# Output layer of a two-stage feed-forward kernel: its three passes taken over the three output blocks in turn, the low activations last

## The chip, the cores and the metric

One core of a Trainium2 chip runs the whole kernel in one launch. The metric is the device time of one execution in microseconds (us), the median of several runs. Before the change three runs gave 842.54, 845.31 and 846.46 us, so the median is 845.31 us.

## The reference, cut to what matters

Three layers stand behind one another. The first is a recurrence with complex decay over 768 steps for 2 x 8 heads of width 48. The change does not touch it. The second and the third are feed-forward layers over 1536 tokens of width 384:

```python
h = x @ w_in                                   # 384 -> 2048
g = np.maximum(h, 0.0) + np.log1p(np.exp(-np.abs(h)))
x = g @ w_out                                  # 2048 -> 384

p = domain_probs / (domain_probs.sum(-1, keepdims=True) + 1e-09)
for e in range(E):                             # 4 experts, 384 -> 1024 -> 384
    h = np.maximum(x @ w1[e], 0.0)
    out += p[:, e:e + 1] * (h @ w2[e])
```

## The kernel before, in words

The recurrence takes the first 234 us of the span. After it come six stages of one form, the rest of the span. A stage holds 1024 hidden rows: two stages make the second layer (`st` 0 and 1, softplus), and one stage makes each of the four experts (`st` 2 to 5, relu). In each stage three token blocks of 512 tokens (`tb`) pass through. The first of them is written out, the other two run in a loop.

In a token block the 1024 hidden rows are eight row blocks of 128. The loop in `token_block` of the tensor engine (L939) goes over them. For row block `i` it first makes the hidden layer (`hidden`, L915) into one of four banks `h_bank`: 3 chunks of the input width, three passes each, nine matmuls. Then it makes the output layer (`outputs`, L932) of the row block that lies three behind (`LAG = 3`): for each of the three output blocks `j` of 128 columns, each in a bank of its own of `o_bank`, three passes, nine matmuls again. I call nine such matmuls a step. The eight row blocks add up in `o_bank`; the first (`f == 0`) opens the sum.

A product is made of three passes because weights and activations are split into a high and a low half (`wh`, `wl`; `gh`, `gl`). `three` (L909) issues low weights with high activations (L911), high weights with low activations (L912), and high weights with high activations (L913), into the same bank one behind the other. So every matmul's line is that of the helper.

Who makes what the output step needs: ScalarE writes the high half `gh` (L796 in the softplus stages, L811 in the others) and counts up `g_hi`. VectorE then subtracts it and writes the low half `gl` (L845, L888), and counts up `g_ready`. In the softplus stages VectorE first sets the sign bit (L833), ScalarE takes exp and log (L787, L791), VectorE adds the relu (L839). VectorE does this for row blocks `f`, `f-1` and `f-2` in one turn (L873 to L892), and in the turn of `f == 2` it then empties the three banks of the token block before (`end_block`, L848, with L859, L861 or L863; each copy counts up `o_read`). In stage 0 a reciprocal (L866) follows these copies. ScalarE's and VectorE's orders are fixed by the program, and the semaphores alone tie the engines together.

Before the output step the tensor engine waits for `g_ready` (L950), and in the step of `f == 0` for `o_read` too, ahead of each output block (L953). The last matmul of the step counts up `o_done`, for which ScalarE waits before it writes the same `gh` buffer again, and VectorE before it empties the banks. GpSimd splits the weights of the next stage into halves (L137, L140) from pieces that SP loads, and the tensor engine waits for all of them at the start of a stage (L942). After the loops nine matmuls for each output block are left, in a loop of their own (L959).

Of the kernel before, what the change touches and what calls it, by code (L numbers as in the profile page):

```python
# [22 lines left out]
P = 128  # L23
# [8 lines left out]
KC = DM // P  # L32
FS = 1024
NF = FS // P
NE = 4
LAG = 3
# [17 lines left out]
def build(nc, qn, kn, vn, ar, ai, consts, dp, weights, out):  # L54
    with ExitStack() as ctx:
        def sb(name, shape, dt=F32, stack=ctx):
            return stack.enter_context(nc.sbuf_tensor(name, shape, dt))

        def sem(name):
            return ctx.enter_context(nc.semaphore(name))  # L60
# [4 lines left out]
        wh = [sb("wh0", [P, WCOLS], F32R)]  # L65
        wl = [sb("wl0", [P, WCOLS], F32R)]
# [33 lines left out]
        NH = 4  # L100
        acc = sb("acc", [P, KC, TOK])
        gh = sb("gh", [P, NH, TB], F32R)
        gl = sb("gl", [P, NH, TB], F32R)
# [12 lines left out]
        def first_of(w):  # L116
            return w[:, 0:KC * FS].rearrange("p (k f) -> p k f", k=KC)

        def second_of(w):
            return w[:, KC * FS:WCOLS].rearrange("p (f d) -> p f d", f=NF)  # L120
# [55 lines left out]
        with ExitStack() as ps:  # L176
# [5 lines left out]
            @block.sync  # L182
            def _(sy):
                def load(t, src, c, s, name):
                    sy.dma_start(t[:, s, :], src[bass.ds(c, 1), :, :]).then_inc(done[f"{name}{s}"], 16)

                def period(i, s, which):
                    squares, decays, phases, scores, outputs = which
                    if squares:
                        wait(sy, "neg", i)  # L190
                        load(t_ar, ar, i + 1, 1 - s, "ld_ar")
                        wait(sy, "tan", i)
                        load(t_ai, ai, i + 1, 1 - s, "ld_ai")
                    if decays:

                        if not isinstance(i, int) or i > 1:
                            sy.wait_ge(w_used, i - 1)
                        sy.dma_start(stg[:, s, :], weights[0, :, bass.ds(i * PIECE, PIECE)]
                                     ).then_inc(first_w[s], 16)
                    if phases:  # L200
                        wait(sy, "q_im", i - 2)
                        wait(sy, "q_re", i - 2)
                        load(t_q, qn, i - 1, 1 - s, "ld_q")
                        wait(sy, "k_im", i - 2)
                        load(t_k, kn, i - 1, 1 - s, "ld_k")
                    if phases:

                        wait(sy, "exp_l", i)
                        sy.dma_start(ends[:, bass.ds(i - 1, 1), :], t2[LAST:LAST + 1, 1 - s, :].unsqueeze(1)
                                     ).then_inc(done[f"ends{1 - s}"], 16)  # L210
                    if scores:
                        wait(sy, "kv", i - 3)
                        load(t_v, vn, i - 2, s, "ld_v")

                load(t_ar, ar, 0, 0, "ld_ar")
                load(t_ai, ai, 0, 0, "ld_ai")
                sy.dma_start(cst[:], consts).then_inc(loaded_c, 16)
                pipeline(sy, period)
# [470 lines left out]
        e_in, e_exp, e_log, g_hi = sem("e_in"), sem("e_exp"), sem("e_log"), sem("g_hi")  # L689
        g_ready, o_done, o_read = sem("g_ready"), sem("o_done"), sem("o_read")  # L690
# [5 lines left out]
        with ExitStack() as ps:  # L696
            h_bank = [ps.enter_context(nc.psum_tensor(f"h_bank{i}", [P, TB], F32)) for i in range(NH)]
            o_bank = ps.enter_context(nc.psum_tensor("o_bank", [P, KC, TB], F32))
            block = ps.enter_context(nc.Block())

            def tok_of(tb):
                return bass.ds(tb * TB, TB)

            def token_blocks(eng, token_block):


                for st in range(NST):
                    token_block(st, 0, (st - 1, NTB - 1) if st else None)
                    with eng.Fori(1, NTB) as tb:
                        token_block(st, tb, (st, tb - 1))  # L710
# [196 lines left out]
            @block.tensor  # L907
            def _(pe):
                def three(dst, wt_h, wt_l, in_h, in_l, start, stop):  # L909

                    pe.matmul(dst, wt_l, in_h, start=start, stop=False)  # L911
                    pe.matmul(dst, wt_h, in_l, start=False, stop=False)  # L912
                    return pe.matmul(dst, wt_h, in_h, start=False, stop=stop)  # L913

                def hidden(st, tb, i):  # L915

                    k = (tb + st * NTB) * NF + i
                    h1, l1 = first_of(wh[st % 2]), first_of(wl[st % 2])
                    cs = slice(i * P, (i + 1) * P)

                    if st < NS1:
                        pe.wait_ge(h_read, k + 1)
                    elif st == NS1 and isinstance(tb, int) and i < NH:
                        pe.wait_ge(h_read, k + 1)
                    else:
                        pe.wait_ge(g_ready, k + 1)
                    for c in range(KC):
                        mm = three(h_bank[i % NH][:], h1[:, c, cs], l1[:, c, cs], xh[:, c, tok_of(tb)],
                                   xl[:, c, tok_of(tb)], c == 0, c == KC - 1)
                    mm.then_inc(h_ready, 1)  # L930

                def outputs(st, f, j):  # L932

                    h2, l2 = second_of(wh[st % 2]), second_of(wl[st % 2])
                    cs = slice(j * P, (j + 1) * P)
                    return three(o_bank[:, j, :], h2[:, f, cs], l2[:, f, cs], gh[:, f % NH, :],
                                 gl[:, f % NH, :], f == 0, f == NF - 1)

                def token_block(st, tb, before):  # L939
                    n = tb + st * NTB  # L940
                    if isinstance(tb, int):
                        pe.wait_ge(w_used, (st + 1) * PIECES)  # L942
                    if st == NS1:
                        pe.wait_ge(x_ready, tb + 1)
                    for i in range(NF):
                        hidden(st, tb, i)
                        if i < LAG and not before:
                            continue
                        f = (i - LAG) % NF
                        pe.wait_ge(g_ready, n * NF + i - LAG + NH + 1)  # L950
                        for j in range(KC):
                            if f == 0:
                                pe.wait_ge(o_read, n * KC + j + 1)  # L953
                            mm = outputs(st if i >= LAG else before[0], f, j)
                        mm.then_inc(o_done, 1)

                token_blocks(pe, token_block)

                for j in range(KC):  # L959
                    for f in range(NF - LAG, NF):  # L960
                        if j == 0:
                            pe.wait_ge(g_ready, (NST * NTB - 1) * NF + f + NH + 1)
                        mm = outputs(NST - 1, f, j)
                    mm.then_inc(last_done, 1)
# [44 lines left out]
```

## Time and profile before

| what | value |
|---|---|
| runs, median | 842.54, 845.31, 846.46 us; 845.31 us |
| profiled execution, first to last instruction (span) | 843.7 us |
| profiled execution, its whole time | not on the page; the median lies 1.6 us above the span |
| tensor engine, matmuls (PE) | 780.1 us busy, 92% |
| tensor engine, weight loads (PEld) | 645.7 us, 77% |
| VectorE, GpSimd, ScalarE | 49%, 40%, 34% |
| mean granted clock of the tensor engine | 0.935 |

The matmuls overlap in the records: one of 0.39 us is followed by the next 0.23 us after its start. So busy shares say little, and the distance from start to start says how fast the engine goes. Idle time before a matmul is counted in the profile from the modelled end of the matmul ahead of it, so it comes out smaller than the delay of the start.

### The profile page before, as it was taken

What the parts mean: (1) busy time and instruction counts of PE and PEld (TensorE: products, weight loads), DVE (VectorE), ACT (ScalarE), POOL (GpSimd) and SP (SyncE); (2) the same over time, 40 slices, a digit from 0 to 9 for tenths busy, and PEclk for the clock granted to TensorE, in tenths of its full rate; (3) what the DMA queues carried; (4) which work ended last, traced back from release to release, by engine and by line L of the source; (5) the groups of instructions that cost most, each with busy time, mean ns of one, the idle gap of its engine ahead of it and who ended that gap; (6) DMA issues with size and microseconds to landing.
All of it is one profiled execution on the core that took longest, in us unless ns stands there. A gap on an engine that the chain in (4) does not pass through costs nothing.

```text
span 843.7 us, 10450 instructions
## 1 busy us (share of the span) xinstructions
PE 780.1 (92%) x3636; PEld 645.7 (77%) x3636; DVE 411.5 (49%) x624; ACT 290.2 (34%) x487; POOL 339.6 (40%) x275
## 2 busy tenths in 40 slices
PE   1489887899889999999999999999999999999998
PEld 0288776788878787788888888888888888788886
DVE  4998999997435765746553212212122122121222
ACT  5676566754244435345532111111111111111110
POOL 2665655572157333580005154262462452520210
PEclk9976778775789999999999999999999999999999
DMA  3213211320041111130001020120110101000111
GB/s 102 64 60 103 75 59 59 92 88 20 1 152 51 50 50 50 50 102 12 0 0 51 1 62 24 38 63 14 50 43 27 56 26 37 12 13 0 50 35 52
DMA packets 22627, 39.94 MB, mean 47 GB/s; under 512 B 2880, under 2 KB 10688, under 8 KB 22592
## 3 DMA queue, kind: packets, MB, share of 16 engines
q1 hardware_dynamic: 20768, 33.20, 12.9%
q0 software_dynamic: 1824, 6.29, 2.3%
q8 instruction: 20, 0.33, 0.2%
q14 instruction: 15, 0.12, 0.0%
HBM read 37.10 MB, written 2.36 MB: 47 GB/s over the span
## 4 chain that ended last, share of the span: by engine, by line
PE 66%; issue 2%; DVE 2%; POOL 1%; DMA 0%; DVEq 0%; POOLq 0%
PE o_bank L911 11%; PE h_bank L911 11%; PE o_bank L913 11%; PE o_bank L912 11%; PE h_bank L913 11%; PE h_bank L912 11%; POOL wh L137 0%; DVE gl L845 0%; DVE acc L859 0%; DMA dpe<-dp 0%; DVE gf L839 0%; DVE sp L833 0%; DVE yo L863 0%; POOL wl L140 0%; DVE yo L903 0%
## 5 line engine op out<-in xcount | busy, mean ns | idle before, releaser
L888 DVE SCALAR_TENSOR_TENSOR gl<-h_bank,gh 128x512 fp32r<-128x512 f32 x96 | 66.4, 691 | 295.0 <-ACT gh L811 295.0
L911 PE MATMUL h_bank<-xh,wl 128*128 (+1 forms) x432 | 171.9, 398 | 3.6 <-DVE ones L823 3.5
L911 PE MATMUL o_bank<-gh,wl 128*128 128x512 f32 x432 | 170.0, 394 | 3.9 <-DVE gl L845 3.9
L811 ACT ACTIVATE gh<-h_bank 128x512 fp32r<-128x512 f32 x96 | 57.4, 598 | 337.4 <-PE h_bank L913 337.4
L913 PE MATMUL h_bank<-xh,wh 128*128 (+1 forms) x432 | 171.2, 396 | 0.0
L912 PE MATMUL h_bank<-xl,wh 128*128 (+1 forms) x432 | 170.3, 394 | 0.0
L913 PE MATMUL o_bank<-gh,wh 128*128 128x512 f32 x432 | 168.9, 391 | 0.0
L912 PE MATMUL o_bank<-gl,wh 128*128 128x512 f32 x432 | 168.8, 391 | 0.0
L140 POOL TENSOR_TENSOR wl<-stg,wh 128x512 f32 (+1 forms) x72 | 98.3, 1366 | 9.6 <-POOL wh L137 7.6
L911 PEld LDWEIGHTS o_bank<-gh,wl 128*128 128x128 f32 x432 | 81.1, 188 | 23.7 <-DVE gl L845 5.6
L911 PEld LDWEIGHTS h_bank<-xh,wl 128*128 128x128 f32 x432 | 81.7, 189 | 22.7 <-issue 3.9
L137 POOL TENSOR_TENSOR wh<-stg,unit 128x512 f32 (+1 forms) x72 | 82.1, 1141 | 37.5 <-DMA stg<-weights 20.2
L913 PEld LDWEIGHTS h_bank<-xh,wh 128*128 128x128 f32 x432 | 81.5, 189 | 19.9
L912 PEld LDWEIGHTS h_bank<-xl,wh 128*128 128x128 f32 x432 | 81.7, 189 | 18.9
L913 PEld LDWEIGHTS o_bank<-gh,wh 128*128 128x128 f32 x432 | 81.1, 188 | 18.4
L912 PEld LDWEIGHTS o_bank<-gl,wh 128*128 128x128 f32 x432 | 81.1, 188 | 18.2
L744 POOL TENSOR_TENSOR acc<-yo,acc 128x1536 f32 (+1 forms) x8 | 28.1, 3512 | 141.0 <-DVE yo L863 141.0
L833 DVE TENSOR_SCALAR sp<-h_bank 128x512 uint32<-128x512 uint32 x48 | 32.9, 686 | 81.9 <-PE h_bank L913 81.9
L787 ACT ACTIVATE sp<-sp 128x512 f32<-128x512 f32 x48 | 30.4, 632 | 107.3 <-DVE sp L833 107.2
L759 POOL TENSOR_TENSOR share<-dpe,rs 128x512 f32<-128x512 f32 x12 | 15.4, 1285 | 105.9 <-DVE acc L861 71.1
L845 DVE TENSOR_TENSOR gl<-gf,gh 128x512 fp32r<-128x512 f32 x48 | 40.1, 835 | 0.1
L508 PEld LDWEIGHTS bank<-qt,kt 96*128 96x128 f32 x192 | 25.4, 210 | 15.7 <-issue 15.2
(101 smaller groups left out, 965.9 us busy)
## 6 DMA issues: line engine op xcount, KB each, us to landing
stg<-weights SPq DMA_DIRECT2D x72, 256.0 KB, 2.6
dpe<-dp POOLq DMA_DIRECT2D x15, 256.0 KB, 3.6
t_ar<-re_rows SPq DMA_DIRECT2D x12, 192.0 KB, 2.4
t_ai<-im_rows SPq DMA_DIRECT2D x12, 192.0 KB, 2.5
t_q<-q_rows SPq DMA_DIRECT2D x12, 192.0 KB, 3.7
t_k<-k_rows SPq DMA_DIRECT2D x12, 192.0 KB, 3.8
t_v<-v_rows SPq DMA_DIRECT2D x12, 192.0 KB, 2.6
yo<-dp POOLq DMA_DIRECT2D x3, 768.0 KB, 4.8
```

The lines of the kernel that those rows point to most:

```text
L137: pool.tensor_tensor(wh[buf][:, cs], stg[:, slot, :], unit[:].broadcast_to([P, PIECE]), ALU.mult).then_inc(w_hi, 1)
L140: pool.tensor_tensor(wl[buf][:, cs], stg[:, slot, :], wh[buf][:, cs].bitcast(F32), ALU.subtract).then_inc(w_used, 1)
L508: mm = pe.matmul(b_tr[hh][:, h * P:(h + 1) * P], kt[:, 4 * hh + h, :], qt[:, 4 * hh + h, :], start=True, stop=True)
L744: pool.tensor_tensor(acc[:, :, tok_of(tb)], yo[:], acc[:, :, tok_of(tb)], ALU.add).then_inc(y_added, 1)
L787: act.activation(sp[:, f % 2, :], sp[:, f % 2, :], ACT.Exp).then_inc(e_exp, 1)
L811: act.activation(gh[:, f % NH, :], h_bank[f % NH][:], ACT.Relu).then_inc(g_hi, 1)
L833: dve.tensor_scalar(sp[:, f % 2, :].bitcast(U32), h_bank[f % NH][:].bitcast(U32), 0x80000000, None, ALU.bitwise_or).then_inc(e_in, 1)
L845: dve.tensor_tensor(gl[:, f % NH, :], gf[:, f % 2, :], gh[:, f % NH, :].bitcast(F32), ALU.subtract).then_inc(g_ready, 1)
L888: dve.scalar_tensor_tensor(gl[:, f % NH, :], h_bank[f % NH][:], 0.0, gh[:, f % NH, :].bitcast(F32), ALU.max, ALU.subtract).then_inc(g_read ...
L911: pe.matmul(dst, wt_l, in_h, start=start, stop=False)
L912: pe.matmul(dst, wt_h, in_l, start=False, stop=False)
L913: return pe.matmul(dst, wt_h, in_h, start=False, stop=stop)
```

## The change

The output step no longer calls `three` for one output block after the other. It runs each pass over the three output blocks: low weights with high activations for `j` = 0, 1, 2, then high weights with high activations, then high weights with low activations. The wait ahead of the step is for `g_hi`; the wait for `g_ready` stands ahead of the third pass. The waits for `o_read` stand ahead of the first three matmuls of the step of `f == 0`. The number of matmuls, their operands and their banks are the same. The steps after the loops keep the old order, by `outputs`.

```diff
-                        pe.wait_ge(g_ready, n * NF + i - LAG + NH + 1)
+                        own = st if i >= LAG else before[0]
+                        h2, l2 = second_of(wh[own % 2]), second_of(wl[own % 2])
+                        g_h, g_l = gh[:, f % NH, :], gl[:, f % NH, :]
+                        pe.wait_ge(g_hi, n * NF + i - LAG + 1)
                         for j in range(KC):
                             if f == 0:
                                 pe.wait_ge(o_read, n * KC + j + 1)
-                            mm = outputs(st if i >= LAG else before[0], f, j)
+                            pe.matmul(o_bank[:, j, :], l2[:, f, j * P:(j + 1) * P], g_h, start=f == 0, stop=False)
+                        for j in range(KC):
+                            pe.matmul(o_bank[:, j, :], h2[:, f, j * P:(j + 1) * P], g_h, start=False, stop=False)
+                        pe.wait_ge(g_ready, n * NF + i - LAG + NH + 1)
+                        for j in range(KC):
+                            mm = pe.matmul(o_bank[:, j, :], h2[:, f, j * P:(j + 1) * P], g_l, start=False,
+                                           stop=f == NF - 1)
                         mm.then_inc(o_done, 1)
```

## Rows read from the trace of the kernel before

**Rows 1.** The page's slices: matmul busy tenths and granted clock in tenths.

```profile
PE   1489887899889999999999999999999999999998
PEclk9976778775789999999999999999999999999999
```

**Rows 2.** The chain that ended last, its shares by engine and line.

```profile
PE o_bank L911 11%; PE h_bank L911 11%; PE o_bank L913 11%; PE o_bank L912 11%; PE h_bank L913 11%; PE h_bank L912 11%; POOL wh L137 0%; DVE gl L845 0%; DVE acc L859 0%; DMA dpe<-dp 0%; DVE gf L839 0%; DVE sp L833 0%; DVE yo L863 0%; POOL wl L140 0%; DVE yo L903 0%
```

**Rows 3.** The page's groups: output matmuls, two weight loads (count, busy, mean, idle).

```profile
L911 PE MATMUL o_bank<-gh,wl 128*128 128x512 f32 x432 | 170.0, 394 | 3.9 <-DVE gl L845 3.9
...
L913 PEld LDWEIGHTS o_bank<-gh,wh 128*128 128x128 f32 x432 | 81.1, 188 | 18.4
L912 PEld LDWEIGHTS o_bank<-gl,wh 128*128 128x128 f32 x432 | 81.1, 188 | 18.2
```

**Rows 4.** The waits: who for whom, us in total, times (and longest).

```profile
PE o_bank L911 <- DVE gl L845: 3.9, 4, 1.5
PEld h_bank L911 <- POOL wl L140: 0.5, 1, 0.5
```

**Rows 5.** The timeline (start us, us), first token block of stage 0.

```profile
242.69 0.61 ACT L796 CAST gh<-gf 128x512 fp32r<-128x512 f32 x1
...
243.91 1.33 DVE L845 TENSOR_TENSOR gl<-gf,gh 128x512 fp32r<-128x512 f32 x1
...
244.32 0.39 PE L913 MATMUL h_bank<-xh,wh 128*128 128x512 f32 x1
...
245.30 0.50 PE L911 MATMUL o_bank<-gh,wl 128*128 128x512 f32 x1 [0.59 <-DVE gl L845]
...
245.64 0.39 PE L912 MATMUL o_bank<-gl,wh 128*128 128x512 f32 x1
```

**Rows 6.** The timeline, second token block of stage 0.

```profile
276.75 0.60 ACT L796 CAST gh<-gf 128x512 fp32r<-128x512 f32 x1
...
282.50 0.40 PE L913 MATMUL h_bank<-xh,wh 128*128 x1
...
283.02 0.68 DVE L845 TENSOR_TENSOR gl<-gf,gh 128x512 fp32r<-128x512 f32 x1
...
283.76 0.50 PE L911 MATMUL o_bank<-gh,wl 128*128 128x512 f32 x1 [0.86 <-DVE gl L845]
...
284.82 0.68 DVE L845 TENSOR_TENSOR gl<-gf,gh 128x512 fp32r<-128x512 f32 x1
```

**Rows 7.** The timeline, third token block of stage 0.

```profile
316.81 0.40 PE L913 MATMUL h_bank<-xh,wh 128*128 x1
...
318.07 0.51 PE L911 MATMUL o_bank<-gh,wl 128*128 128x512 f32 x1 [0.87 <-DVE gl L845]
```

**Rows 8.** The timeline, first token block of stage 1.

```profile
351.27 0.40 PE L913 MATMUL h_bank<-xh,wh 128*128 128x512 f32 x1
...
351.64 1.51 DVE L845 TENSOR_TENSOR gl<-gf,gh 128x512 fp32r<-128x512 f32 x1
...
353.21 0.50 PE L911 MATMUL o_bank<-gh,wl 128*128 128x512 f32 x1 [1.54 <-DVE gl L845]
```

**Rows 9.** The timeline of stage 3: two steps (hidden, output of f = 0), VectorE's emptying.

```profile
579.71 0.39 PE L911 MATMUL h_bank<-xh,wl 128*128 x1
...
580.07 1.89 DVE L863 TENSOR_TENSOR yo<-o_bank,share 128x512 f32<-128x512 f32 x3 [0.90 <-PE o_bank L913]
...
581.81 0.39 PE L911 MATMUL o_bank<-gh,wl 128*128 128x512 f32 x1
...
583.87 0.39 PE L911 MATMUL h_bank<-xh,wl 128*128 x1
```

**Rows 10.** The timeline after the loops: first and tenth matmul of the rest.

```profile
833.54 0.39 PE L911 MATMUL o_bank<-gh,wl 128*128 128x512 f32 x1
...
835.58 0.39 PE L911 MATMUL o_bank<-gh,wl 128*128 128x512 f32 x1
```

**Rows 11.** Windows: busy us and counts by engine, then clock, DMA share, GB/s.

```profile
234.00:239.00 5.00, 5.00 (x12) 3.90 (x13) 0.69 (x1) 1.07 (x2) 2.36 (x3) 0.50 0.65 209
```

## The prediction, made before the changed kernel ran

> **What bounds the kernel now.** I start with the slices of the page. From the twelfth slice on, about 234 us, the matmul row stands at 8 or 9 tenths, and from the thirteenth on the granted clock reads 9, which means 0.9 or more of full speed [rows 1]. So over 600 of the 844 us the tensor engine works nearly without a break, at its upper level of 2.4 GHz. The chain of waits says the same: the six kinds of matmul hold 11% of the span each, and no other line reaches 1% [rows 2]. Next come the waits, which tell what a new order could free. For the low half of the activations (`gl`, L845) the tensor engine waits four times in the whole run, 3.9 us in total, and that wait is the only thing that the group L911 on `o_bank` is held by [rows 3, 4]. One weight load waits 0.5 us for GpSimd's split weights at the start of a stage [rows 4]. Everything else of the 600 us is the pace of the matmuls themselves. It is read from start to start in the timeline: nine hidden matmuls take 579.71 to 581.81, 2.10 us, and nine output matmuls 581.81 to 583.87, 2.06 us, so about 0.23 us each [rows 9]. The change neither adds nor removes a matmul. It can only touch the four waits, and the pace of the output steps.
>
> **The four waits, one by one.** The old order needs `gl` from the second matmul on, and waits for it ahead of the first. The new one needs only `gh` for six matmuls, 6 x 0.23 = 1.38 us, and `gl` from the seventh on.
>
> First wait: the last hidden matmul starts at 244.32, so the output step could start at 244.55. It starts at 245.30, which is 0.75 late, when `gl` is there (243.91 + 1.33 = 245.24). The next matmul follows after 0.34 instead of 0.23, because its weights were not loaded ahead: 0.11 more. `gh` was ready at 242.69 + 0.61 = 243.30 [rows 5]. So the new step starts at 244.55, its third pass would start at 245.93, and `gl` is there 0.69 before. All 0.86 go.
>
> Second wait: the step could start at 282.73 and starts at 283.76, 1.03 late, and I add the same 0.11 for the weights. `gh` of this row block was done at 277.35, long before, because VectorE lost its time with the copies and the reciprocal that stand between two of its turns. `gl` ends at 283.70 [rows 6]. The third pass would start at 284.11, so the wait is gone with 0.41 to spare: 1.14.
>
> Third wait: 317.04 against 318.07, the same pattern one token block later [rows 7]: 1.14.
>
> Fourth wait: 351.50 against 353.21, 1.71, and 0.11: 1.82. Here `gl` ran for 1.51 us, until 353.15 [rows 8]. The third pass would start at 351.50 + 1.38 = 352.88, so 0.33 of the wait stays, now ahead of the third pass, and the 0.11 with it. 1.38 go.
>
> The sum is 0.86 + 1.14 + 1.14 + 1.38 = 4.52 us. The profile's own 3.9 us fits: it counts from the modelled end of the matmul before, 0.39 after its start, so each of its four figures is 0.16 smaller than the delay of the start, and it has not the 0.11 [rows 4, 5].
>
> **What is late next.** After the second wait the next row block's third pass would come at 282.73 + 2.06 + 2.10 + 1.38 = 288.27, and its `gl` is there at 284.82 + 0.68 = 285.50 [rows 6, 9]. So the wait is not handed on. In the stages behind, the tensor engine never waited for `gl` [rows 4], and there all helpers run at its own tact, so an earlier start moves them along. The 0.5 us for the split weights I leave: GpSimd's work of that token block hangs on `o_done` of the block before, and moves with it.
>
> **The waits that are added or moved.** One wait more per step stands ahead of the third pass, 141 times (144 steps less the three of the rest). Queued behind it on the tensor engine are three matmuls and the next hidden step. The low bound of its price is 0; the high bound is the 0.11 of a weight load that didn't go ahead [rows 5], 141 x 0.11 = 15.5 us. The nearest row is the step of `f == 0`: it has three waits more than the others, two of them in its midst, and takes 2.06 us all the same [rows 9]. I take 0, because `gl` is there long before, except in the four places.
>
> The three waits for `o_read` come closer together. The third output block was needed six matmuls after the step's start, and is now needed two after it. VectorE's three copies end at 580.07 + 1.89 = 581.96; the matmul that needs the third bank starts at 581.81 + 0.46 = 582.27, and its weight load one matmul before, at 582.04 [rows 9]. So the cover shrinks to 0.31 us, or 0.08 if the wait holds the weight load. There are 17 such steps. With the cover gone it costs up to 17 x 0.11 = 1.9 us; below nothing it cannot go, as a wait gives nothing back. I take 0.2.
>
> **The pace.** The output bank now changes with each matmul instead of each third, and no two matmuls in turn use the same weights. The trace before has no such step. The nearest rows: 2.06 for the output step as it is, where the bank changes three times; 2.10 for nine matmuls into one bank; 2.04 after the loops, from 833.54 to 835.58, for nine matmuls into one bank with little else going on [rows 9, 10]. That more changes of bank would be dearer doesn't show in them. The bounds are 141 x (2.04 - 2.06) = -2.8 us and 141 x (2.10 - 2.06) = +5.6 us. I take 0, since operands and engines beside it are those of the 2.06.
>
> On the weights, the page counts 432 loads for L912 and 432 for L913, of 188 ns each, so the second matmul with the same weights loads them again today [rows 3]. The Trainium skill ("TensorE: Matmul & The Clock Gate", section Part 2, the steps of a matmul) says that weights may stay in the array over many matmuls, loaded once. By that rule the old order could have saved every second load of `wh` and the new one would lose that; by the rows there is nothing to lose, and the measurement decides.
>
> **The sum.** -4.52 for the waits, +0.2 for `o_read`, 0 for the rest: -4.3 us. The span goes from 843.7 to 839.4. The profiled execution's whole time is not given; the median lies 1.6 above its span, and I carry this over: 845.3 - 4.3 = 841.0 us. That is 0.51% less, just on the 0.5% that a measurement of this kernel can tell from no change (841.1 us), and the three runs before lie 3.9 us apart. So faster and same are about equally likely even where the mechanism is right.
>
> **The rivals.** *The wait within the step breaks the loading ahead.* If a semaphore wait between two matmuls keeps the next weight load from going under the matmul before, each step pays up to 0.11 [rows 5]: 841.0 + 15.5 = 856.5 us, slower than before. It decides from 0.03 us a step, where 141 x 0.03 eats the gain. For it: the wait is new in 141 places. Against: the step with three more waits is no longer [rows 9].
>
> *The output steps go at the pace of the hidden ones*, 2.10: 846.6 us, the gain lost to the order. For it: that pace is in the trace. Against: the operands are those of 2.06. *Or at that of the rest*, 2.04: 838.2 us; against it, the rest has quieter engines beside it [rows 10].
>
> *The time comes back as a later wait*, on `gl` of the next row block or on split weights at a stage's start: about three quarters returned, some 844.3 us. For it: VectorE is late in all these places. Against: 285.50 is 2.8 us before it is needed [rows 6].
>
> *The change does not do what it says*: if `gh` were as late as `gl`, the wait would only change its name and the time stay at 845.3 us. Against: 243.30 and 277.35 are both ahead of the step's start [rows 5, 6].
>
> *The clock falls.* Where the granted clock was 0.50, twelve matmuls took 5.00 us, 0.42 each [rows 11]. If the frequent change of bank made the engine idle briefly and the output steps fell to that level, 141 x 9 x 0.19 = 241 us would come on top: 1082 us. Against: the bank changes already at each third matmul, and the clock stands at 9 to the end [rows 1]. The Trainium skill (the same page, section on a second failure mode, the cycling through output banks) reports such a kernel, whose clock swung between both levels; this trace shows none of it.
>
> **How the numbers follow.** The forecast gets 0.58, with its own range of 839.2 to 842.8 us, and the spread of the runs puts 0.36 of it below 841.1 and 0.22 above. The slow pace gets 0.12, the quick pace 0.09, the returned wait 0.11, the change of name 0.02, the broken loading 0.07, the clock 0.01. Faster is 0.36 + 0.09 = 0.45; same is 0.22 + 0.12 + 0.11 + 0.02 = 0.47; slower is 0.07 + 0.01 = 0.08. The range of 837.8 to 845.4 us takes in the quick pace, the returned wait and half of the slow pace. It leaves out the broken loading, the clock, the rest of the slow pace and the change of name's upper part, some 0.16.
>
> **What would show it.** The waits of the tensor engine for L845 should fall from four to one, ahead of a third pass in the first token block of stage 1, and no wait for L796 should come up. Output steps should last 2.06 us, with the first load of the third pass under the matmul before. The steps of `f == 0` should be as long as the others. The prediction is wrong if the output steps are longer than 2.09 us or shorter than 2.04, if a new wait stands ahead of the third pass in the steady stages, or if the stages of the experts change their length at all.

## The result, and the profile after

The changed kernel takes 0.9938 of the time before, with an interval of 0.9911 to 0.9966; on the 845.31 us of before that is 840.1 us, against a forecast of 841.0. The ratio leaves out runs in a slower state, nine of the changed kernel's twenty among them, while the medians of all twenty of each, 846.38 before and 845.62 after, are only 0.1% apart. So by the ratio the kernel is faster by 0.6%, a little over what can be told from no change; how much of this is the change has to be read from the trace. In a later set of runs the same two kernels stood at 0.9964, 0.9921 to 1.0007: the same direction, but here the interval just reaches 1.

The profiled run of the changed kernel has a span of 848.1 us, longer than the 843.7 before. That is the recurrence, which the change doesn't touch: the first hidden matmul starts at 233.75 in the one and at 243.11 in the other. Therefore I compare the kernels from here on by stretches that begin and end with a matmul. From the first hidden matmul to the last output matmul it was 605.68 us before and is 600.73 now: 4.95 us less, where the prediction had 4.3. The timeline's rows of these two matmuls, before and now:

```profile
233.75 0.77 PE L911 MATMUL h_bank<-xh,wl 128*128 128x512 f32 x1 [3.48 <-DVE ones L823]
...
839.43 0.39 PE L913 MATMUL o_bank<-gh,wh 128*128 128x512 f32 x1
```

```profile
243.11 0.76 PE L911 MATMUL h_bank<-xh,wl 128*128 128x512 f32 x1 [3.48 <-DVE ones L823]
...
843.84 0.39 PE L913 MATMUL o_bank<-gh,wh 128*128 128x512 f32 x1
```

Here are the page's groups of the output matmuls of the changed kernel (line, engine, count, busy and mean; behind the second bar the idle time before them), and after them two lines of its waits (in total, times, longest):

```profile
L957 PE MATMUL o_bank<-gh,wl 128*128 128x512 f32 x423 | 120.1, 392 | 0.0
L959 PE MATMUL o_bank<-gh,wh 128*128 128x512 f32 x423 | 120.1, 392 | 0.0
L962 PE MATMUL o_bank<-gl,wh 128*128 128x512 f32 x423 | 119.6, 391 | 0.2 <-DVE gl L845 0.2
```

```profile
PE o_bank L962 <- DVE gl L845: 0.2, 1, 0.2
...
PEld h_bank L911 <- POOL wl L140: 0.3, 1, 0.3
```

Three of the four waits are gone, and one is left, ahead of the third pass; before it were four with 3.9 us in total [rows 3, 4]. The tensor engine never waits for `gh`. (The busy times of L957 to L962 are smaller than those of before because matmuls of one line now stand together and their overlapping records merge. That is no gain.)

Where the second wait was [rows 6], the timeline of the changed kernel now reads (start, duration, and x3 where three of a kind follow one another):

```profile
290.77 0.40 PE L913 MATMUL h_bank<-xh,wh 128*128 x1
...
291.00 0.85 PE L957 MATMUL o_bank<-gh,wl 128*128 128x512 f32 x3
291.29 0.68 DVE L845 TENSOR_TENSOR gl<-gf,gh 128x512 fp32r<-128x512 f32 x1
...
292.38 0.85 PE L962 MATMUL o_bank<-gl,wh 128*128 128x512 f32 x3
...
293.06 0.40 PE L911 MATMUL h_bank<-xh,wl 128*128 x1
```

The output step starts 0.23 us after the last hidden matmul, 0.29 us before VectorE even begins with `gl`. The low half ends at 291.97, the third pass wants it at 292.38: 0.41 to spare, as predicted. Where the fourth wait was [rows 8]:

```profile
357.25 0.39 PE L913 MATMUL h_bank<-xh,wh 128*128 128x512 f32 x1
357.25 0.65 PEld L957 LDWEIGHTS o_bank<-gh,wl 128*128 128x128 f32 x3
...
357.48 0.85 PE L957 MATMUL o_bank<-gh,wl 128*128 128x512 f32 x3
357.62 1.56 DVE L845 TENSOR_TENSOR gl<-gf,gh 128x512 fp32r<-128x512 f32 x1
...
358.17 0.85 PE L959 MATMUL o_bank<-gh,wh 128*128 128x512 f32 x3
...
359.23 0.53 PEld L962 LDWEIGHTS o_bank<-gl,wh 128*128 128x128 f32 x3 [0.64 <-DVE gl L845]
359.23 0.97 PE L962 MATMUL o_bank<-gl,wh 128*128 128x512 f32 x3 [0.21 <-DVE gl L845]
```

The third pass should start at 358.86 and starts at 359.23, when `gl` is there (357.62 + 1.56 = 359.18). The 0.97 in place of 0.85 is the weight load (`PEld`) that did not go ahead: it starts at 359.23 with the pass, while that of L957 started 0.23 ahead of its pass. 0.37 + 0.12 = 0.49 us of the wait are left; 0.44 was predicted.

The step of `f == 0` in the same token block of stage 3 as [rows 9], with VectorE's emptying of the banks ahead of it:

```profile
584.72 1.89 DVE L863 TENSOR_TENSOR yo<-o_bank,share 128x512 f32<-128x512 f32 x3 [0.89 <-PE o_bank L962]
...
586.46 0.85 PE L957 MATMUL o_bank<-gh,wl 128*128 128x512 f32 x3
...
588.52 0.39 PE L911 MATMUL h_bank<-xh,wl 128*128 x1
```

VectorE is through at 586.61, 0.15 after the step's start, and the step takes 2.06 us as before. The other sixteen such steps take 2.06 to 2.08 us in both kernels. So neither the closer `o_read` waits nor the change of bank with each matmul shows.

### The profile page after: what moved, and what is told of

Its sections match the earlier page's. It is cut to its first block, busy times and chain, and to the rows that moved or that the text cites. A ratio compares the mean times of both kernels' runs of the same rounds, so it can differ in the third digit from the quotient of the medians.

```text
span 848.1 us, 10474 instructions
## 1 busy us (share of the span) xinstructions
PE 786.7 (93%) x3636; PEld 655.8 (77%) x3636; DVE 417.4 (49%) x624; ACT 290.7 (34%) x487; POOL 337.2 (40%) x275
## 4 chain that ended last, share of the span: by engine, by line
PE 70%; DVE 1%; issue 0%; DVEq 0%
PE h_bank L911 12%; PE h_bank L913 12%; PE h_bank L912 12%; PE o_bank L962 11%; PE o_bank L957 11%; PE o_bank L959 11%; PE o_bank L913 0%; PE o_bank L911 0%; PE o_bank L912 0%; DVE gl L845 0%; DVE acc L859 0%; DVE yo L903 0%; DVE acc L905 0%; DVE sp L833 0%; DVE gf L839 0%
## 5 line engine op out<-in xcount | busy, mean ns | idle before, releaser
L957 PE MATMUL o_bank<-gh,wl 128*128 128x512 f32 x423 | 120.1, 392 | 0.0
L959 PE MATMUL o_bank<-gh,wh 128*128 128x512 f32 x423 | 120.1, 392 | 0.0
L962 PE MATMUL o_bank<-gl,wh 128*128 128x512 f32 x423 | 119.6, 391 | 0.2 <-DVE gl L845 0.2
L140 POOL TENSOR_TENSOR wl<-stg,wh 128x512 f32 (+1 forms) x72 | 96.6, 1341 | 9.6 <-POOL wh L137 7.6
L957 PEld LDWEIGHTS o_bank<-gh,wl 128*128 128x128 f32 x423 | 79.3, 188 | 18.4
L962 PEld LDWEIGHTS o_bank<-gl,wh 128*128 128x128 f32 x423 | 79.4, 188 | 17.9 <-DVE gl L845 0.6
L508 PEld LDWEIGHTS bank<-qt,kt 96*128 96x128 f32 x192 | 29.4, 240 | 20.4 <-issue 20.4
L508 PE MATMUL bank<-qt,kt 96*128 96x128 f32 x192 | 31.4, 332 | 14.3 <-DVE kt L409 14.3
```

The lines of the kernel that those rows point to most:

```text
L140: pool.tensor_tensor(wl[buf][:, cs], stg[:, slot, :], wh[buf][:, cs].bitcast(F32), ALU.subtract).then_inc(w_used, 1)
L508: mm = pe.matmul(b_tr[hh][:, h * P:(h + 1) * P], kt[:, 4 * hh + h, :], qt[:, 4 * hh + h, :], start=True, stop=True)
L957: pe.matmul(o_bank[:, j, :], l2[:, f, j * P:(j + 1) * P], g_h, start=f == 0, stop=False)
L959: pe.matmul(o_bank[:, j, :], h2[:, f, j * P:(j + 1) * P], g_h, start=False, stop=False)
L962: mm = pe.matmul(o_bank[:, j, :], h2[:, f, j * P:(j + 1) * P], g_l, start=False, stop=f == NF - 1)
```

## The experiments

The measure is the time from the start of the second token block of stage 0 to the start of the second of stage 1: three blocks that hold the second, third and fourth wait. For the kernel before and the changed one, the timeline's rows of the first matmul of those two blocks are:

```profile
264.06 0.40 PE L911 MATMUL h_bank<-xh,wl 128*128 x1
...
367.87 0.39 PE L911 MATMUL h_bank<-xh,wl 128*128 x1
```

```profile
272.33 0.40 PE L911 MATMUL h_bank<-xh,wl 128*128 x1
...
372.51 0.39 PE L911 MATMUL h_bank<-xh,wl 128*128 x1
```

103.81 us before and 100.18 after, 3.63 less; the prediction's terms for these three waits add up to 1.14 + 1.14 + 1.38 = 3.66. The first token block of stage 0 is left out of this measure, since the clock comes up at another point of it in each run.

Theory W says that the gain is the waits, as far as the matmuls that don't need `gl` cover them. Rival P says that the order itself sets the pace. A second rival from the prediction says that a wait within the step breaks the loading ahead.

The edits of the next four experiments are shown against the changed kernel, that of the fifth against the kernel before.

**New order, old wait.** The passes go over the blocks as in the change, but the whole step waits for the low half.

```diff
-                        pe.wait_ge(g_hi, n * NF + i - LAG + 1)
+                        pe.wait_ge(g_ready, n * NF + i - LAG + NH + 1)
...
-                        pe.wait_ge(g_ready, n * NF + i - LAG + NH + 1)
```

> The new order of the passes, but the old wait: g_ready ahead of the whole step, none within it. Measure: the feed-forward stretch, from the start of the first hidden matmul to the start of the last output matmul (605.68 us before, 600.73 changed), since the recurrence ahead of it varies by several us from run to run. Theory W (the gain is the four waits for the low half, covered by six matmuls): all four waits come back, 605.2 to 605.9 us. Rival P (the order itself sets the pace, the waits are a side show): 600.5 to 601.2 us. Whole time: W says 1.00 of before, P says 0.994.

The waits of the tensor engine, the `gl` that the first of them was for, and the two block starts:

```profile
PE o_bank L957 <- DVE gl L845: 3.5, 4, 1.5
```

```profile
242.98 0.98 DVE L845 TENSOR_TENSOR gl<-gf,gh 128x512 fp32r<-128x512 f32 x1
```

```profile
262.79 0.40 PE L911 MATMUL h_bank<-xh,wl 128*128 x1
...
366.60 0.39 PE L911 MATMUL h_bank<-xh,wl 128*128 x1
```

All four waits are back, and the three blocks take 103.81 us, to the hundredth the time before. So the order alone brings nothing. The whole stretch took 604.29 us, which misses W's 605.2 to 605.9, for reasons that are not the order. The first block was 29.16 us instead of 30.31: nine of its matmuls went at the lower clock level instead of thirteen, and its wait cost 0.51 us instead of 0.86, as `gl` took 0.98 us there instead of 1.33 [rows 5]. And the wait for GpSimd's weights at the start of the last stage was 0.2 shorter. Whole time against before: 0.9983 (0.9947 to 1.0019).

**Cover of two matmuls.** The old order of the blocks, low activations last within a block.

```diff
-                        for j in range(KC):
...
-                        pe.wait_ge(g_ready, n * NF + i - LAG + NH + 1)
-                        for j in range(KC):
+                            if j == 0:
+                                pe.wait_ge(g_ready, n * NF + i - LAG + NH + 1)
```

> The old order of the blocks (three passes of one block, then the next), but within a block the low activations last, and g_ready waited for ahead of the third matmul alone. Cover is two matmuls, 0.46 us, at each of the four waits. W: 4 x 0.46 = 1.84 less than before, so 603.4 to 604.0 us, with four waits left of 0.29, 0.57, 0.57 and 1.25 us, ahead of the third matmul of the step. If the going over the blocks in turn is what brings the gain (P): 605.2 to 605.9.

```profile
PE o_bank L961 <- DVE gl L845: 1.9, 3, 1.1
```

```profile
265.63 0.40 PE L911 MATMUL h_bank<-xh,wl 128*128 x1
...
368.12 0.39 PE L911 MATMUL h_bank<-xh,wl 128*128 x1
```

102.49 us: 1.32 less than before, where three times 0.46 are 1.38. The stretch was 603.67, in W's range. The gain comes without the going over the blocks in turn, and goes with the cover. (The profile lists three waits, not four; the first was too short there for its modelled idle time.)

**Cover of three matmuls.** Passes over the blocks, the low activations in the second pass.

```diff
-                        for j in range(KC):
-                            pe.matmul(o_bank[:, j, :], h2[:, f, j * P:(j + 1) * P], g_h, start=False, stop=False)
                         pe.wait_ge(g_ready, n * NF + i - LAG + NH + 1)
...
+                            pe.matmul(o_bank[:, j, :], h2[:, f, j * P:(j + 1) * P], g_l, start=False, stop=False)
+                        for j in range(KC):
+                            mm = pe.matmul(o_bank[:, j, :], h2[:, f, j * P:(j + 1) * P], g_h, start=False,
```

> Passes over the blocks in turn as in the change, but the low activations in the second pass; g_ready is waited for ahead of the fourth matmul. Cover is three matmuls, 0.69 us. W: 4 x 0.69 = 2.76 less than before, 602.4 to 603.1 us, with four waits left of about 0.06, 0.34, 0.34 and 1.02 us. P (order alone): 600.5 to 601.2.

```profile
PE o_bank L960 <- DVE gl L845: 1.2, 3, 0.9
```

```profile
271.13 0.40 PE L911 MATMUL h_bank<-xh,wl 128*128 x1
...
372.91 0.39 PE L911 MATMUL h_bank<-xh,wl 128*128 x1
```

101.78 us: 2.03 less, where three times 0.69 are 2.07. The stretch was 602.17, 0.2 under the expected range, again by the first block. With covers of zero, two, three and six matmuls the three blocks took 103.81, 102.49, 101.78 and 100.18 us, so each matmul of cover is worth its own 0.23 us for each wait, until the wait is used up.

**Seven more waits in each output step** of the changed kernel, all for counts that are there already.

```diff
+                            if j:
+                                pe.wait_ge(g_hi, n * NF + i - LAG + 1)
                             pe.matmul(o_bank[:, j, :], l2[:, f, j * P:(j + 1) * P], g_h, start=f == 0, stop=False)
                         for j in range(KC):
+                            pe.wait_ge(g_hi, n * NF + i - LAG + 1)
...
-                        pe.wait_ge(g_ready, n * NF + i - LAG + NH + 1)
                         for j in range(KC):
+                            pe.wait_ge(g_ready, n * NF + i - LAG + NH + 1)
```

> The changed kernel with a wait ahead of each of the nine matmuls of the output step: g_hi ahead of the first six, g_ready ahead of the last three, so seven more than in the change, all of them for counts reached long before. W: a wait whose count is there costs nothing, 600.5 to 601.2 us. Rival (a wait breaks the loading ahead of weights): 7 x 141 x 0.11 = 109 us more, 709 us; at 0.01 us a wait still 610.6.

```profile
232.25 0.76 PE L911 MATMUL h_bank<-xh,wl 128*128 128x512 f32 x1 [3.48 <-DVE ones L823]
...
260.75 0.40 PE L911 MATMUL h_bank<-xh,wl 128*128 x1
...
360.93 0.39 PE L911 MATMUL h_bank<-xh,wl 128*128 x1
```

The three blocks take 100.18 us, as in the changed kernel, and the whole stretch 600.02, which is 0.5 below the expected range: the first block takes 28.50 us here, against 29.22. The waits are there: on the 2592 matmuls of the stretch the trace has 1483 of them, and 496 in the changed kernel, 987 less. They cost nothing that can be seen. The rival of the broken loading ahead has fallen: only a wait that isn't fulfilled showed the 0.11.

**The reciprocal moved, old order.** The kernel before; VectorE's reciprocal stands three turns later.

```diff
-                    if st == 0:
-                        dve.wait_ge(dp_sum, tb * NE + NE)
-                        dve.reciprocal(rs[:, tok_of(tb)], yo[:, 0, :]).then_inc(rs_ready, 1)
+
+                def share_base(tb):
+                    dve.wait_ge(dp_sum, tb * NE + NE)
+                    dve.reciprocal(rs[:, tok_of(tb)], yo[:, 0, :]).then_inc(rs_ready, 1)
...
+                        if f == LAG + 2 and before and before[0] == 0:
+                            share_base(before[1])
```

> The kernel before, with one thing moved: VectorE's reciprocal of stage 0 stands three turns later (at the end of the turn of f == 5 instead of behind the copies of f == 2). Measure: the three token blocks behind the first one (second and third of stage 0, first of stage 1), 103.81 us together before, 100.18 changed. W (the waits are there because copies and reciprocal stand between two low halves): the three waits go without any change of the order, 34.3 to 33.2, 34.3 to 33.2, 35.2 to 33.4, together 99.6 to 100.1. In its new place the reciprocal makes VectorE 3.34 - 2.1 = 1.2 us late, where the low half is about 2.0 us ahead. Rival (VectorE as a whole is short of time there): the wait comes up at f == 5 instead, and the sum stays above 102.5.

In the kernel before, the copies and the reciprocal ahead of the second wait [rows 6] were:

```profile
276.82 1.89 DVE L859 COPY acc<-o_bank 128x512 f32 x3 [0.21 <-PE o_bank L913]
278.63 3.34 DVE L866 RECIPROCAL rs<-yo 128x512 f32 x1
```

With the reciprocal moved, the block starts, and the place behind the moved reciprocal in the first block of stage 1:

```profile
268.03 0.40 PE L914 MATMUL h_bank<-xh,wl 128*128 x1
...
360.46 3.34 DVE L867 RECIPROCAL rs<-yo 128x512 f32<-128x512 f32 x1
...
364.86 1.03 DVE L845 TENSOR_TENSOR gl<-gf,gh 128x512 fp32r<-128x512 f32 x1
...
365.43 0.40 PE L916 MATMUL h_bank<-xh,wh 128*128 128x512 f32 x1
...
365.95 0.50 PE L914 MATMUL o_bank<-gh,wl 128*128 128x512 f32 x1
...
368.13 0.39 PE L914 MATMUL h_bank<-xh,wl 128*128 x1
```

100.10 us: the reciprocal beside the copies was the reason for the three waits, and without it the old order is as short as the new. The first wait, in a block that has no reciprocal ahead of it, is still there with 0.53 us. One short wait came up behind the new place, in stage 1, where `gl` took 1.03 us beside GpSimd's splitting: 0.29 and the 0.11 of the weight load. The expected 33.4 us for that block were therefore 33.75; the sum is at the upper end of what was expected.

**The reciprocal moved, new order.** The same edit in the changed kernel.

> The changed kernel with the reciprocal moved as well. W: only the rest of the wait in the first block of stage 1 is left to go, 0.44 us, so the three blocks take 99.6 to 99.9 us against 100.18, and the two measures don't add up to more. Whole time against the kernel before: 0.991 to 0.997. Rival (order and reciprocal act on different waits): the gains add, 3.6 + 3.6 less than 103.81, 96.5 us.

```profile
261.74 0.40 PE L914 MATMUL h_bank<-xh,wl 128*128 x1
...
361.43 0.39 PE L914 MATMUL h_bank<-xh,wl 128*128 x1
```

99.69 us, and no wait for `gl` is left in the run. The two measures don't add up; they act on the same waits. By its trace this is the shortest of all, 599.81 us from first to last matmul. Its whole time against before was 0.9970 (0.9931 to 1.0009), which can't be told from the changed kernel's beside it.

**The changed kernel again.**

> The changed kernel once more, beside e6 on the same chip. W: the three blocks take 100.1 to 100.3 us again, the feed-forward stretch 600 to 601.5 by the clock at its start; whatever else the whole time moves comes from the recurrence ahead of it. Ratio to the kernel before 0.991 to 0.997.

```profile
264.49 0.40 PE L911 MATMUL h_bank<-xh,wl 128*128 x1
...
364.67 0.39 PE L911 MATMUL h_bank<-xh,wl 128*128 x1
```

100.18 us once more, and a stretch of 600.55; the ratio is the 0.9964 given above. The three blocks repeat to the hundredth, while whole times of one kernel lay up to 20 us or more apart (839.46 to 859.36 for the kernel before in this set).

## Why the prediction was right, point by point

**The four waits (-4.52).** The mechanism was right, and three of the four terms were right to 0.05 us: in the second and third block 1.14 and 1.16 went (1.14 each predicted), in the fourth 1.33 (1.38). The undoing of the wait alone brought all of it back, and a partial cover brought back the part that was worked out. The first term, 0.86, can't be checked by a length, as the clock moves that block by about a microsecond. But the rows of the changed kernel show that its first output step doesn't wait:

```profile
253.03 1.46 DVE L845 TENSOR_TENSOR gl<-gf,gh 128x512 fp32r<-128x512 f32 x1
...
253.67 0.86 PE L957 MATMUL o_bank<-gh,wl 128*128 128x512 f32 x3
...
255.06 0.39 PE L962 MATMUL o_bank<-gl,wh 128*128 128x512 f32 x1
```

The step starts 0.23 after the last hidden matmul, and `gl` is there at 254.49, 0.57 before the third pass and 0.82 after the step's start, where the old order would have waited for it. So the mechanism holds for the first wait too, but its size is that of one run: this `gl` took 0.85 to 1.46 us in the nine traces, 1.33 in the kernel before, and where the old wait stood in other runs it cost 0.51 and 0.53 us.

**`o_read` (+0.2).** Mis-sized: it costs nothing that shows. The steps of `f == 0` have 2.06 us as before. This is the term that the runs refuted, and it is small.

**The added wait (0)** was right, and the test with seven more is stronger than the argument from the step of `f == 0`.

**The pace (0)** was right. The token blocks of the experts' stages, 33.1 to 33.5 us each, kept their lengths to 0.03 us, but for the one ahead of the last stage, which waits for GpSimd. The bounds of -2.8 and +5.6 were far too wide for what was there. Nothing was lost on the weights either: in both orders each matmul of a step has a load of its own, of 188 ns.

**What made up the rest.** The stretch lost 4.95 instead of 4.3. Of this, 3.63 are the three waits, 1.09 the first block, and 0.22 a shorter wait for GpSimd's weights at the start of the last stage. That last part is no effect of the change: in the second run of the changed kernel this wait was 0.5 again. The first block can be taken apart by the starts: the 0.86 of the wait are gone, and the other 0.2 to 0.3 are the clock, as thirteen matmuls went at the lower level before (some 0.43 us from start to start) and eleven in the changed kernel. With the old wait put back that block was as short, 29.16 against 29.22, so its length alone proves nothing.

**Luck.** That 840.1 lies within 1 us of 841.0 is in part luck: the interval of the ratio is over 4 us wide, and the medians of all runs differ by 0.8 us only. What the experiments confirm is the sum of the three waits and its mechanism.

**The rivals.** The broken loading ahead and the slow pace are refuted by a run each. The returned wait doesn't show: no later wait for `gl` came up. (Three quarters of 4.3 returned would have been 844.2 us, not 844.3.) The clock stayed at 9 from the thirteenth slice on.

**Which was badly judged**: the spread of the whole time. I took it from three runs that lay 3.9 us apart; twenty runs lay 15 us apart before and 29 after. The forecast of one median of few runs could have missed on that alone.

## What to carry to other kernels

Where an engine is full, look for the few waits that stand between its instructions, and ask which of the instructions behind the wait need its result at all: those that don't, moved ahead, are worth their own time, wait by wait, and never more than the wait and the load behind it. Then ask why the result is late. Here one long instruction of a helper, placed between two short ones that somebody waits for, made three of four waits; moving it was worth as much as turning the order of 1269 matmuls. A gain of half a per cent is seen in a stretch of the trace that both kernels share, long before it is seen in whole times.

## What the runs showed of the hardware

A semaphore wait of the tensor engine whose count is there already showed no cost, even ahead of every matmul of a step: three token blocks take 100.18 us with seven more in each step, as without. An unfulfilled one cost the wait and 0.11 us, as its weights were not loaded under the matmul before: at 359.23 load and pass start together.

The same subtraction of VectorE, `gl` of 128x512 in the softplus stages, took 0.68 us at 291.29 and 1.56 us at 357.62 in one run of the changed kernel; the one was ready 0.41 us before the third pass, the other kept it waiting. What makes it longer was not tested.

The recurrence in front, the same in all kernels, took from 232.25 to 243.11 us. The windows of its first 230 us in the changed kernel and in the one with seven more waits (wall time, then busy times and counts by engine, granted clock, DMA share, GB/s):

```profile
0.00:230.00 230.00, 176.92 (x982) 159.86 (x983) 195.38 (x307) 137.18 (x241) 114.38 (x102) 0.75 0.22 66
```

```profile
0.00:230.00 230.00, 170.67 (x1044) 152.20 (x1044) 199.68 (x315) 137.99 (x243) 116.19 (x102) 0.81 0.22 66
```

The run with the mean clock of 0.81 has more matmuls done by then than the one with 0.75. Both clock levels alternate in this part, and its length moves the whole time more than the change does. That the clock is the cause of the scatter wasn't tested, and the mean clock alone doesn't order the runs: with 0.78 in this window the first hidden matmul started at 233.75 in the kernel before, and at 238.97 in the one with the reciprocal moved in the old order.
